# Strassen's scheme for four more first-layer units of the first expert, with its token sums formed earlier on GpSimd

## The edit

Expert 0 does units 0, 1, 4, 5, 6 and 7 by Strassen's scheme, and only units 2 and 3 plainly; the order of its last four units is changed, so that the first half of the tokens comes first. The seven products of unit 0 are spread over the last steps of the rational block and the gate's matmuls. For that, GpSimd forms the sums of the weight blocks for j = 0 and 1, the sums of the token blocks of the first half, and most of their low parts within the last rational chunk; ScalarE splits these token sums after step 12 of it. VectorE's sums of Strassen products for unit 1 are placed between the two halves of Sinkhorn rounds. The buffers are laid out anew. GpSimd's sequence after the rounds is reordered too. Cut to its core:

```diff
-        UNITS = ((0, 0), (1, 0), (0, 1), (1, 1), (2, 1), (3, 1), (2, 0), (3, 0))
-        PLAIN = 6
+        UNITS = ((0, 0), (1, 0), (0, 1), (1, 1), (2, 0), (3, 0), (2, 1), (3, 1))
+        PLAIN = (2, 3)
         NU = len(UNITS)
         YU = 2 * CT
         QUARTERS = ((0, 0), (1, 1), (1, 0), (0, 1))
+        HB = (2, 3, 0, 1)
...
+            def opening_products(step):
+
+                if step == 0:
+                    pe.wait_ge(w1_lo, 1)
+                    pe.wait_ge(hid_read, MC * FT - 1)
+                    combined(0, A11, 0, "B11", 0, True, p1_done)
+                if step == 1:
+                    pe.wait_ge(t_lo, 2)
+                    pe.wait_ge(hid_read, MC * FT)
+                    combined(0, S2, 0, T2, 1, True, p6_done)
+                    pe.wait_ge(p1_copied, 1)
+                    combined(0, A12, 0, "B21", 0, False, p2_done)
+                if step == 2:
+                    pe.wait_ge(t_lo, 3)
+                    pe.wait_ge(gate_copied, 1)
+                    combined(0, S3, 0, "T3", 2, True, p7_done)
+                    pe.wait_ge(gate_copied, 2)
+                    combined(0, S1, 0, T1, 3, True, p5_done)
+                if step == 3:
+                    pe.wait_ge(u3_done, 1)
+                    combined(0, A22, 0, T4, 2, False, p4_done)
+                if step == 4:
+                    pe.wait_ge(c22_done, 1)
+                    combined(0, S4, 0, "B22", 3, False, p3_done)
...
-                        plain_quarter(0, f + AHEAD - FT - (MC - 1))
+                        opening_products(f + AHEAD - FT - (MC - 1))
...
             def first_expert():
-                plain_quarter(0, 2)
+                opening_products(2)
                 gate_rows(MC - 1)
-                plain_quarter(0, 3)
+                opening_products(3)
                 gate_transposes()
+                opening_products(4)
                 for kind, s in expert_plan(0):
                     if kind == "Y":
                         expert_out(0, s)
-                    elif s < PLAIN:
+                    elif s in PLAIN:
...
+                if c == MC - 1 and f == 12:
+                    split_sums(0)
...
                 act.wait_ge(t_sum, 4 * c + 4)
                 if c == 0:
+                    act.wait_ge(hid_done, (MC - 1) * FT + 14)
+                else:
                     act.wait_ge(y_done, 4 * YU)
-                else:
-                    act.wait_ge(plain_done, 4 * PLAIN)
...
+            def in_gap(r):
+
+                if r == 0:
+                    sum_u2(0, 1)
+                    sum_u3(0, 1)
+                if r == 1:
+                    sum_c22(0, 1)
+                    hidden_lo(0, 1, 0)
+                if r == 2:
+                    sum_c21(0, 1)
+                    hidden_lo(0, 1, 1)
+                    sum_c12(0, 1)
+                if r == 3:
+                    hidden_lo(0, 1, 2)
+                    hidden_lo(0, 1, 3)
+                if r in (4, 5):
+                    hidden_lo(0, 2, 2 * (r - 4))
+                    hidden_lo(0, 2, 2 * (r - 4) + 1)
+                if r in (6, 7):
+                    hidden_lo(0, 3, r - 6)
...
             def first_expert():
+                sum_u2(0, 0)
+                x2_lo_part(MC - 1, (0,))
+                sum_u3(0, 0)
+                x2_lo_part(MC - 1, range(1, DT))
+                sum_c22(0, 0)
                 hidden_lo(0, 0, 0)
+                gate_pads()
+                sum_c21(0, 0)
                 hidden_lo(0, 0, 1)
-                x2_lo_part(MC - 1)
-                gate_pads()
+                gate_start()
+                sum_c12(0, 0)
                 hidden_lo(0, 0, 2)
+                gate_exponent()
                 hidden_lo(0, 0, 3)
-                gate_start()
-                gate_exponent()
+                dve.wait_ge(sk_exp, 1)
+                for r in range(SINK):
+                    sinkhorn_rows(r)
+                    in_gap(r)
+                    sinkhorn_columns(r)
+                hidden_lo(0, 3, 2)
+                hidden_lo(0, 3, 3)
...
+                first = isinstance(e, int) and e == 0
                 pool.wait_ge(raw1_in, (n + 1) * 32)
-                if plain and j < 2:
-                    wh, wl = (w1h_e, w1l_e) if j == 1 else (w1h[b], w1l[b])
-                    pool.wait_ge(hid_done, (MC - 1) * FT + (10, FT)[j])
-                    carry_wait()
-                    pool.tensor_scalar(wh[:, 0:3, :, :], raw1[:, 1:4, :, :], 1.0, 0.0, ALU.mult, ALU.add)
-                    pool.tensor_scalar(wh[:, 3, :, :], slot(A21), 1.0, 0.0, ALU.mult, ALU.add).then_inc(w1_hi, 1)
-                    pool.wait_ge(w1_hi, n + 1)
-                    lo_part(wl[:, 0:3, :, :], raw1[:, 1:4, :, :], wh[:, 0:3, :, :])
-                    lo_part(wl[:, 3, :, :], slot(A21), wh[:, 3, :, :]).then_inc(w1_lo, 1)
-                    return
-                m = (e - 1) * NJ + j + 2
-                if plain:
-                    pool.wait_ge(plain_done, 4 * w1_free(0, j))
-                    pool.tensor_scalar(a21[b][0][:], slot(A21), 1.0, 0.0, ALU.mult, ALU.add).then_inc(a21_hi, 1)
-                    pool.tensor_scalar(w1h[b][:, 0:3, :, :], raw1[:, 1:4, :, :], 1.0, 0.0, ALU.mult, ALU.add).then_inc(w1_hi, 1)
-                    pool.wait_ge(a21_hi, j - 1)
-                    lo_part(a21[b][1][:], slot(A21), a21[b][0][:])
-                    pool.wait_ge(w1_hi, n + 1)
-                    lo_part(w1l[b][:, 0:3, :, :], raw1[:, 1:4, :, :], w1h[b][:, 0:3, :, :]).then_inc(w1_lo, 1)
                 add(slot(S1), slot(A21), slot(A22)).then_inc(w1_sum, 1)
                 sub(slot(S3), slot(A11), slot(A21)).then_inc(w1_sum, 1)
-                pool.wait_ge(w1_sum, m * 4 + 2)
+                pool.wait_ge(w1_sum, n * 4 + 2)
                 sub(slot(S2), slot(S1), slot(A11)).then_inc(w1_sum, 1)
-                pool.wait_ge(w1_sum, m * 4 + 3)
+                pool.wait_ge(w1_sum, n * 4 + 3)
                 sub(slot(S4), slot(A12), slot(S2)).then_inc(w1_sum, 1)
-                pool.wait_ge(w1_sum, m * 4 + 4)
-                if plain:
-                    pool.tensor_scalar(w1h[b][:, 3:7, :, :], raw1[:, 4:8, :, :], 1.0, 0.0, ALU.mult, ALU.add).then_inc(s_hi, 1)
-                    pool.wait_ge(s_hi, j - 1)
-                    lo_part(w1l[b][:, 3:7, :, :], raw1[:, 4:8, :, :], w1h[b][:, 3:7, :, :]).then_inc(s_lo, 1)
-                    return
-                pool.wait_ge(p3_done, w1_free(e, j) - PLAIN)
+                pool.wait_ge(w1_sum, n * 4 + 4)
+                if first and j == 0:
+                    pool.wait_ge(hid_done, (MC - 1) * FT + 4)
+                elif first and j == 1:
+                    pool.wait_ge(mlp_done, (MC - 1) * FT + 4)
+                elif first:
+                    pool.wait_ge(plain_done, 4 * (j - 1))
+                else:
+                    pool.wait_ge(p3_done, w1_free(e, j) - len(PLAIN))
                 carry_wait()
                 pool.tensor_scalar(w1h[b][:], raw1[:, 1:8, :, :], 1.0, 0.0, ALU.mult, ALU.add).then_inc(w1_hi, 1)
+                if first and j < 2:
+                    pool.wait_ge(mlp_done, (MC - 1) * FT + (6, 7)[j])
+                    pool.tensor_scalar(a21[b][0][:], slot(A21), 1.0, 0.0, ALU.mult, ALU.add).then_inc(a21_hi, 1)
+                    pool.wait_ge(a21_hi, j + 1)
+                    lo_part(a21[b][1][:], slot(A21), a21[b][0][:])
+                if first and j == 0:
+                    pool.wait_ge(hid_done, (MC - 1) * FT + 8)
...
             def token_sums(c):
 
                 B11, B12, B21, B22 = (xs[:, i, :, :] for i in range(4))
-                at_least(pool, t_lo, 3 * c)
+                if c == 0:
+                    pool.wait_ge(x2_lo, 2 * DT)
+                    pool.wait_ge(hid_done, (MC - 1) * FT + 10)
+                else:
+                    pool.wait_ge(y_done, YU)
...
             w1_part(0, 0)
+            token_sums(0)
+            w1_part(0, 1)
+            token_lo(0)
             w2_part(0, 0)
-            w1_part(0, 1)
-            pool.wait_ge(mlp_done, MC * FT - 1)
-            w2_part(0, 1)
+            t3_lo(0)
 
             pool.wait_ge(sk_max, 1)
             pool.partition_all_reduce(sk[:, 193:194], sk[:, 192:193], P, RMAX).then_inc(sk_gmax, 1)
             for r in range(SINK):
                 pool.wait_ge(sk_col, r + 1)
                 pool.partition_all_reduce(sk[:, 232:232 + E], sk[:, 220:220 + E], P, RADD).then_inc(sk_colsum, 1)
+            w2_part(0, 1)
             w1_part(0, 2)
-            pool.wait_ge(y_done, YU)
-            token_sums(0)
+            token_sums(1)
             w1_part(0, 3)
             w2_part(0, 2)
-            token_lo(0)
-            t3_lo(0)
-            w2_part(0, 3)
-            token_sums(1)
-            w1_part(1, 0)
             token_lo(1)
             t3_lo(1)
+            w2_part(0, 3)
+            w1_part(1, 0)
             w1_part(1, 1)
```

(160 more changed lines are left out.)

39 lines of the change are left out of this document (13 added, 26 removed).

## The program it belongs to

```
# attention over 2 x 8 heads, 768 tokens, head size 64, masked by cluster
x = attn_out.transpose(0, 2, 1, 3).reshape(1536, 512)
# the rational block: 512 -> 2048 -> 512
h = x @ w_in
P = a[0] + a[1]*h + a[2]*h**2 + a[3]*h**3
Q = 1.0 + abs(b[0])*abs(h) + abs(b[1])*h**2
x = (P / (Q + 1e-6)) @ w_out
# eight experts, 512 -> 1024 -> 512, every token through each, with gates by Sinkhorn rounds
logits = x @ w_gate
P = exp(logits - logits.max())
for _ in range(8):
    P /= P.sum(1, keepdims=True) + 1e-9
    P /= P.sum(0, keepdims=True) + 1e-9
    P *= N / E
out = sum over e of P[:, e:e+1] * (maximum(x @ w1[e], 0) @ w2[e])
```

## Baseline

| profiled execution of the kernel before | |
|---|---|
| its span | 1512.5 us |
| TensorE (PE) busy | 1506.2 us (100%) |
| VectorE (DVE) busy | 1034.2 us (68%) |
| ScalarE (ACT) busy | 558.9 us (37%) |
| GpSimd (POOL) busy | 572.7 us (38%) |
| granted TensorE clock | 1.000 |
| share of PE in the chain that ended last | 98% |

### Its profile

The page is one execution under the profiler, slowest core; times in us unless marked ns, Lnnn a source line. Parts: engine busy times, 40 slices in busy tenths (PEclk is TensorE's granted clock), DMA queues, the critical chain, the costliest instruction groups (busy, mean ns, idle before and its releaser), DMA issues.

```text
span 1512.5 us, 23561 instructions
## 1 busy us (share of the span) xinstructions
PE 1506.2 (100%) x7828; PEld 1350.9 (89%) x7828; DVE 1034.2 (68%) x1730; ACT 558.9 (37%) x1115; POOL 572.7 (38%) x415
## 2 busy tenths in 40 slices
PE   9999999999999999999999999999999999999999
PEld 8999998888888898899898999989889998989898
DVE  8888888999889564665656565555655565555655
ACT  7889898778676311111111111111111111111111
POOL 4456652100002249844324344262442433434310
PEclk9999999999999999999999999999999999999999
DMA  6778765000001001011011010110101101101002
GB/s 155 195 175 197 193 161 161 0 1 1 1 15 42 28 15 42 15 53 46 14 43 43 28 43 14 42 56 14 42 14 42 42 28 42 36 20 56 14 15 84
DMA packets 77296, 84.28 MB, mean 56 GB/s; under 512 B 7296, under 2 KB 55712, under 8 KB 77216
## 3 DMA queue, kind: packets, MB, share of 16 engines
q1 hardware_dynamic: 77216, 83.33, 19.9%
HBM read 54.65 MB, written 3.19 MB: 38 GB/s over the span
## 4 chain that ended last, share of the span: by engine, by line
PE 98%; DVE 1%; ACT 1%; issue 0%; DMA 0%; POOL 0%; SPq 0%; DVEq 0%; POOLq 0%; ACTq 0%
PE ps L935 12%; PE ps L936 12%; PE ps L934 11%; PE ps L784 9%; PE ps L782 9%; PE ps L783 9%; PE ps L682 4%; PE ps L698 4%; PE ps L821 3%; PE ps L823 3%; PE ps L731 3%; PE ps L822 3%; PE ps L730 3%; PE ps L729 3%; PE ps L664 2%; PE ps L665 2%
## 5 line engine op out<-in xcount | busy, mean ns | idle before, releaser
L1550 DVE SCALAR_TENSOR_TENSOR acc<-ps,gate,acc 128x512 f32<-128x512 f32 x371 | 278.1, 749 | 186.2 <-PE ps L936 186.2
L936 PE MATMUL ps<-w2h,hl 128*128 128x512 f32 x742 | 289.7, 390 | 0.0
L935 PE MATMUL ps<-w2l,hh 128*128 128x512 f32 x742 | 289.6, 390 | 0.0
L934 PE MATMUL ps<-w2h,hh 128*128 128x512 f32 x742 | 288.6, 389 | 0.0
L1150 ACT ACTIVATE hh<-ps 128x384 fp32r<-128x384 f32 x256 | 119.6, 491 | 339.5 <-PE ps L784 216.3
L1203 ACT ACTIVATE p1s<-ps 128x384 f32<-128x384 f32 x58 | 28.6, 492 | 472.1 <-PE ps L784 472.1
L1506 DVE SCALAR_TENSOR_TENSOR hl<-ps,hh 128x384 fp32r<-128x384 f32 x256 | 141.2, 552 | 88.7 <-ACT hh L1150 82.3
L936 PEld LDWEIGHTS ps<-w2h,hl 128*128 128x128 f32 x742 | 139.3, 188 | 29.0
L935 PEld LDWEIGHTS ps<-w2l,hh 128*128 128x128 f32 x742 | 139.3, 188 | 28.0
L934 PEld LDWEIGHTS ps<-w2h,hh 128*128 128x128 f32 x742 | 139.3, 188 | 27.8
L1757 POOL TENSOR_SCALAR w1h<-raw 128x1792 fp32r<-128x1792 f32 x28 | 47.7, 1704 | 288.7 <-PE ps L784 288.2
(11 more groups left out here) (210 smaller groups left out, 3147.6 us busy)
## 6 DMA issues: line engine op xcount, KB each, us to landing
raw<-in_w SPq DMA_DIRECT2D x64, 256.0 KB, 3.2
raw<-in_w SPq DMA_DIRECT2D x32, 512.0 KB, 3.4
K<-KH SPq DMA_DIRECT2D x30, 192.0 KB, 2.9
Q<-QH SPq DMA_DIRECT2D x30, 192.0 KB, 3.4
win_raw<-in_w_in SPq DMA_DIRECT2D x16, 256.0 KB, 3.9
Kraw<-in_kT SPq DMA_DIRECT2D x8, 384.0 KB, 3.0
Qraw<-in_qT SPq DMA_DIRECT2D x8, 384.0 KB, 3.9
vraw<-in_v SPq DMA_DIRECT2D x8, 384.0 KB, 4.2
```

The source lines that it names most:

```text
L934: pe.matmul(o, lh, w2hi[:, fh, :], start=(fh == 0), stop=False)
L935: pe.matmul(o, lh, w2lo[:, fh, :], start=False, stop=False)
L936: last = pe.matmul(o, ll, w2hi[:, fh, :], start=False, stop=(fh == 1))
L1550: dve.scalar_tensor_tensor(out=acc[:, tt, :], in0=y, scalar=g, in1=acc[:, tt, :], op0=ALU.mult, op1=ALU.add).then_inc(y_added, 1)
```

## Forecast, written ahead of the run

TensorE was taken to bound the kernel, busy for the whole span. 1514.8 - 4.2 (matmuls) + 8 (holes) + 1.5 (seam) = 1520.1 us; predicted 1520.0 us, range 1510.5 to 1527.0, slower by over 0.2% at 0.60.

## Measured

Slower: a run takes 1.9% more time than it did.

The changed kernel takes 1544.1 us (median of 5 runs, 1543.08 to 1544.25) against 1514.79 us before: ratio 1.0189, 95% interval 1.0178 to 1.0200. The prediction had 1520 us and a range up to 1527 us: the side was right, the size was not. The profiled execution has a span of 1542.2 us against 1512.5 us, so 29.7 us are to be found.

A forecast was written before the change was run, and what follows sets the result against it.

The forecast's parts named there:

- ScalarE's split of the token sums: Last rational chunk: counted inside the predicted 8 us of holes; the experiments' rival blamed it and late operands, no chance given.
- they take turns: VectorE and GpSimd on SBUF: an operation of 0.69 us alone took 2.88 us beside a GpSimd one of 2.72 us.
- the size of the holes: Last rational chunk: 38 us of GpSimd work leaves about 4 us of TensorE holes, 12 us at worst; 8 us taken.
- the allowance for spare time and lead: VectorE in the last rational chunk: 6 us of spare over the remaining steps and 6 us of lead absorb lost time.
- The removed matmuls: Four units converted to Strassen's scheme: 24 matmuls fewer, six worth 1.04 us, give back 4.2 us, all on the path.
- The seam to the experts: x2's low parts and Strassen additions share VectorE with gate and Sinkhorn rounds; fourth and seventh products wait: 1.5 us more.
- The rest of expert 0 has its weights some us early, and expert 1 on is unchanged.: After the seam: no weight waits in the rest of expert 0, no change from expert 1 on; no cost added.

## Afterwards

### Why the prediction had the side right and the size wrong

**The main cause.** The kernel became 29.3 us slower. In the traces it is 29.7 us: costs of 33.9 us, less 4.2 us for the matmuls left out. Of these costs 21.0 us come from GpSimd's operations that read SBUF in the last rational chunk: they hold VectorE, and VectorE then feeds TensorE too late. With nearly all of the two-operand ones from 461 us on replaced by writes of zeros, the kernel took 1524.2 us and nothing of the 21 us was left (the rational block ended 0.9 us ahead of the kernel before, which 6 fewer matmuls explain); with the eight token sums alone replaced, it took 1533.3 us and 9.7 us went. The kernel before, given nothing but eight such additions, got 6.4 us slower; given 17.5 us of GpSimd writes at the same place, it did not get slower at all. ScalarE's split of the token sums, a rival for the holes, stood where it was in the run that lost none. In both kernels VectorE stands idle behind it once, for 1.9 us; in that run this cost TensorE nothing.

**How the two engines share.** The prediction read from one pair of rows that they take turns. That was right, and it was the key reading. Beside GpSimd additions of 1.85 us, VectorE's operations on two SBUF operands took 2.33 us in place of 0.69 us, while those that read PSUM kept 0.68 us. A GpSimd copy with a single SBUF operand held VectorE as well (1.40 us in place of 0.69 us), a write of 2.67 us did not. The Trainium skill, SBUF — State Buffer, section "Who interferes with whom", says that a VectorE instruction with two inputs in SBUF contends with a GpSimd instruction that reads SBUF and not with one that only writes it, and calls the contention an exclusive lock; the traces agree on each of these points.

**The failed step: the size of the holes.** The prediction scaled an average, 4 us lost by VectorE in 9 us of GpSimd work, to 38 us of work: 16 us lost, less 12 us of spare time and lead, thus 4 us of holes; as a worst case 12 us; it took 8 us. Measured, VectorE lost 26 us between 462 and 514 us (the sum of what its operations on two SBUF operands took more than alone), and 26 less the same 12 is 14 us: TensorE waited 13.4 us. So the allowance for spare time and lead was about right, and what was wrong is the rate at which GpSimd's work costs VectorE time, with the 8 us chosen from it. The 9 us of before overlapped idle time and PSUM reads of VectorE, and GpSimd itself was slowed by the turns: it was busy for 45 us, almost without a break for the first 36 us. From one low part to the next VectorE has five operations on two SBUF operands and two that read PSUM. With each of the five behind a GpSimd operation they took 11.2 us (475.70 to 486.88 us: three of 2.3 us, one of 1.5 and one of 1.7 us, and two on PSUM of 0.7 us), where TensorE asks for a low part every 5.4 us. The step should have been sized by operation and turn, not by a share of time.

**The clock.** The prediction had no term for it. Behind the holes TensorE's granted clock fell to half (1.2 of 2.4 GHz) for 17 us within the chunk, with matmuls 0.43 us apart in place of 0.23 us. The 31 matmuls that started in these stretches thus took about 6 us longer (an estimate, 31 x 0.20 us), which is most of the remaining 7.6 us of the 21.0 us; in the run without holes no such stretch was in the chunk. Waits of 13.4 us cost 21.0 us here, half as much again.

**The removed matmuls.** This term, 24 matmuls or 4.2 us, held as far as it can be seen apart: where nothing else happened in the rest of expert 0, the changed kernel's lateness fell by 1.04 us with a block of six left out (from 24.07 to 23.03 us), and the run without holes ended the rational block 0.9 us early.

**The seam to the experts.** Predicted 1.5 us for VectorE's additions between gate, x2 and Sinkhorn rounds; it cost 1.0 us. A wait of 0.4 us for x2's low part is part of it; no run took the rest apart.

**"The rest of expert 0 has its weights some us early, and expert 1 on is unchanged."** Both halves were wrong. Expert 0's second Y unit waited 3.1 us for w2's part for j = 1; with the half-clock stretch behind it this makes the 5.0 us. GpSimd started it 8.1 us after the start of the last plain matmul that it waits for. Before, 6.7 us of idle time stood after the reductions as well, but ahead of weights that nobody needed yet. A copy of one column put on GpSimd in between did not remove the delay.
And the loop over experts 2 to 6, whose VectorE code is the same in substance (294 instructions before, 287 now), lost 1.7 us at each of four turns, 6.9 us. The kernel before lost 6.1 us (median) when nothing but 25 semaphore increments was put into VectorE's stream ahead of the loop, and the changed kernel was rid of its four waits when 231 increments moved the loop on. The timelines at the first turn, of the kernel before, the changed one, and the one with 231 increments (in this order), show VectorE's restart:

```profile
889.81 0.75 DVE L1550 SCALAR_TENSOR_TENSOR acc<-ps,gate,acc 128x512 f32<-128x512 f32 x1 [0.52 <-PE ps L936]
893.00 0.56 DVE L1516 TENSOR_TENSOR u<-ps,p1s 128x384 f32<-128x384 f32 x1 [2.44 <-issue]
```

```profile
912.63 0.75 DVE L1601 SCALAR_TENSOR_TENSOR acc<-ps,gate,acc 128x512 f32<-128x512 f32 x1 [0.52 <-PE ps L944]
917.96 0.56 DVE L1541 TENSOR_TENSOR u<-ps,p1s 128x384 f32<-128x384 f32 x1 [4.58 <-issue]
```

```profile
911.64 0.75 DVE L1605 SCALAR_TENSOR_TENSOR acc<-ps,gate,acc 128x512 f32<-128x512 f32 x1 [0.52 <-PE ps L945]
915.39 0.56 DVE L1542 TENSOR_TENSOR u<-ps,p1s 128x384 f32<-128x384 f32 x1 [2.99 <-issue]
```

"issue" is time in which VectorE waited for nothing that the profile shows: 2.44 and 2.99 us stay hidden behind TensorE's first products, 4.58 us do not. The Trainium skill, Runtime: NRT & Kernel Launch, section "Instruction fetch mechanics", says that instructions are fetched in blocks of 256, and that a taken branch to one outside the current two must wait until it is fetched. The dependence on placement agrees with that; which block is fetched when, the runs do not settle.

With measured terms the sum closes, as it must where they are differences of the same two traces: 1512.5 - 4.2 + 21.0 + 1.0 + 5.0 + 6.9 = 1542.2 us, the span of the changed kernel. The prediction had 8 us in place of 21.0, 1.5 in place of 1.0, and nothing in place of the last two.

### What to carry to other kernels

GpSimd is no free place for arithmetic or copies that read SBUF while VectorE works on two SBUF operands near its limit: count the turns operation by operation, and compare with the pace at which TensorE asks. Plan it for stages in which VectorE reads PSUM or idles, as the kernel before did. After any change of the code ahead of a loop, look at the first instruction of each engine after the loop's turn: 1.7 us per turn came from placement alone here, and 25 instructions of padding were enough to bring it.

### What the runs showed of the hardware

- 22 GpSimd writes of 128x768 took 17.5 us and cost VectorE nothing; 8 additions of the same shape took 18.0 us and stretched its operations on two SBUF operands from 0.7 to 2.3 us. A GpSimd copy with one SBUF operand stretched one from 0.7 to 1.4 us.
- A shift of 25 instructions in VectorE's stream cost 7.1 us over four turns of a loop whose code was unchanged.
- After partition_all_reduce, a COPY on GpSimd ran at once, and the first TENSOR_SCALAR came 7.7 us after the start of the last matmul that it waited for (7.8 to 8.7 us in three other runs).
